# Small matrix products of a chunked recurrence, issued over column quarters of the array instead of halves

## The diff under test

`from_state` and `from_scores` issue each product four times, for 32 steps each, in place of twice for 64. `gain` issues each product twice, for the first 32 and the last 16 of the 48 weight columns, in place of once for all 48. `first_scores`, `coefs` and `scores` stay as they are, and so does every other engine.

```diff
 HALVES = slice(0, P // 2), slice(P // 2, P)
+QUARTERS = tuple(slice(i * P // 4, (i + 1) * P // 4) for i in range(4))
...
                 for p in range(NP_):
                     for half in range(2):
                         at = slice(p * PD + half * D, p * PD + (half + 1) * D)
-                        mm = pe.matmul(bank[half * HP:half * HP + D, at], k_end[u][:, 2 * p + half, 0:D], vr[u][:, at],
-                                       start=True, stop=True)
+                        for d0, d1 in ((0, P // 4), (P // 4, D)):
+                            mm = pe.matmul(bank[half * HP + d0:half * HP + d1, at], k_end[u][:, 2 * p + half, d0:d1],
+                                           vr[u][:, at], start=True, stop=True)
                 mm.then_inc(gain_mm, 1)
...
                 for p in range(NP_):
-                    for rows in HALVES:
+                    for rows in QUARTERS:
                         mm = pe.matmul(bank[rows, p * PD:(p + 1) * PD], rT[u][:, p, rows], state[u][:, p, :],
                                        start=p == 0, stop=False, skip_group_check=True)
                 mm.then_inc(state_mm, 1)
...
                         h = 2 * p + half
-                        for rows in HALVES:
+                        for rows in QUARTERS:
                             mm = pe.matmul(bank[rows, h * D:(h + 1) * D], sc[:, half * NP_ + p, rows],
                                            vr[u][:, h * D:(h + 1) * D], start=False, stop=h == H - 1,
                                            skip_group_check=True)
```

## The program it belongs to

```python
for t in range(S):                                  # B, H, S, D = 2, 8, 768, 48
    kt, vt, rt = k[:, :, t], v[:, :, t], r[:, :, t]
    cur = np.einsum('bhd,bhe->bhde', u[None] * kt, vt)
    y[:, :, t] = np.einsum('bhd,bhde->bhe', rt, state + cur)
    state = w[None, :, :, None] * state + np.einsum('bhd,bhe->bhde', kt, vt)

# second: a normalized two-layer network on the rows of y, 384 -> 1536 -> 384
x = x + np.maximum(layer_norm(x) * g_ln @ w_ch1, 0.0) @ w_ch2
# third: each row goes through one of 8 experts, 384 -> 1024 -> 384
out[b, s] = p[e] * (np.maximum(x[b, s] @ w1[e], 0.0) @ w2[e])
```

## Where the time went without the edit

| what | value |
|---|---|
| time, median of 3 | 384.45 us |
| span of the profiled execution, its own time | 382.3 us |
| TensorE matmul (PE) busy | 370.8 us, 97%, 3056 records |
| TensorE weight load (PEld) busy | 338.3 us, 88%, 3056 records |
| VectorE (DVE) busy | 283.7 us, 74% |
| ScalarE (ACT) busy | 155.2 us, 41% |
| GpSimd (POOL) busy | 137.6 us, 36% |
| mean granted TensorE clock | 0.995 |
| records of L967 (`gain`), L976 (`from_state`), L986 (`from_scores`) | 160, 160, 320 |

### One profiled run, no edit

How to read it: one execution, slowest core, us unless ns; L and a number is a source line. 1 busy time by engine, 2 the same in 40 slices (tenths; PEclk the granted TensorE clock), 3 DMA queues, 4 the chain that set the end, 5 groups by cost and what they waited for, 6 DMA issues and landing times.

```text
span 382.3 us, 8854 instructions
## 1 busy us (share of the span) xinstructions
PE 370.8 (97%) x3056; PEld 338.3 (88%) x3056; DVE 283.7 (74%) x630; ACT 155.2 (41%) x281; POOL 137.6 (36%) x114
## 2 busy tenths in 40 slices
PE   8899999999999999999999999999999999999992
PEld 6799999999999999999999556899999999999981
DVE  7898898888999897889878568798536853647440
ACT  6547303213311230331441353468525852555520
POOL 2999792921760560100004007213332233223231
PEclk9999999999999999999999999999999999999998
DMA  7997903301701610500047574898975197101011
GB/s 203 326 315 216 315 22 110 116 21 34 210 2 42 179 40 24 183 3 21 22 151 243 157 286 145 295 358 287 335 259 174 45 306 275 34 22 47 23 47 42
DMA packets 32925, 56.72 MB, mean 148 GB/s; under 512 B 3293, under 2 KB 20483, under 8 KB 32752
## 3 DMA queue, kind: packets, MB, share of 16 engines
q1 hardware_dynamic: 30576, 49.84, 40.2%
q0 software_dynamic: 2304, 6.30, 5.5%
HBM read 51.41 MB, written 5.51 MB: 149 GB/s over the span
## 4 chain that ended last, share of the span: by engine, by line
PE 90%; DVE 5%; issue 1%; DMA 1%; ACT 1%; POOL 0%; SPq 0%; POOLq 0%; DVEq 0%; ACTq 0%
PE bank L1050 18%; PE bank L938 7%; PE bank L940 7%; PE bank L939 7%; PE bank L1382 5%; PE bank L1354 5%; PE bank L1390 5%; PE bank L1386 5%; PE bank L1358 5%; PE bank L1361 5%; PE bank L1371 3%; PE bank L1283 3%; PE bank L955 3%; PE bank L1260 3%; PE bank L986 2%; PE bank L976 2%
## 5 line engine op out<-in xcount | busy, mean ns | idle before, releaser
L1050 PE MATMUL bank<-xnT_hi,parts 128*128 128x256 f32 x432 | 64.9, 286 | 0.6 <-issue 0.3
L1694 DVE SCALAR_TENSOR_TENSOR stage<-stage 128x384 f32<-128x384 f32 x81 | 59.2, 778 | 0.7 <-DMA stage<-in_gate_rows 0.6
L1050 PEld LDWEIGHTS bank<-xnT_hi,parts 128*128 128x128 f32 x432 | 56.8, 191 | 1.6 <-ACT xnT_hi L727 0.5
L734 ACT ACTIVATE parts<-bank 128x512 fp32r<-128x512 f32 x36 | 21.4, 595 | 88.1 <-PE bank L1050 88.0
L668 POOL DMA_INDIRECT out_y<-late x14 | 20.5, 1462 | 93.9 <-DVE late L1982 93.9
L938 PE MATMUL bank<-parts 128*128 128x384 f32 x144 | 49.3, 342 | 0.0
L940 PE MATMUL bank<-parts 128*128 128x384 f32 x144 | 48.2, 335 | 0.0
L939 PE MATMUL bank<-parts 128*128 128x384 f32 x144 | 48.2, 334 | 0.0
L816 ACT ACTIVATE parts<-stage (+1 forms) x32 | 46.1, 1485 | 0.7 <-DMA stage<-in_w 0.7
L1951 DVE TENSOR_TENSOR parts<-stage,parts x24 | 41.1, 1755 | 4.9 <-ACT parts L816 4.2
L1050 PE MATMUL bank<-xnT_lo,parts 128*128 128x256 f32 x216 | 37.4, 283 | 0.0
(11 more groups left out here) (257 smaller groups left out, 730.4 us busy)
## 6 DMA issues: line engine op xcount, KB each, us to landing
stage<-in_w SPq DMA_DIRECT2D x36, 768.0 KB, 6.7
stage<-in_w_ch SPq DMA_DIRECT2D x6, 768.0 KB, 8.2
arena<-in_k_t SPq DMA_DIRECT2D x12, 224.0 KB, 4.8
arena<-in_r_t SPq DMA_DIRECT2D x12, 224.0 KB, 4.1
arena<-in_v_rows SPq DMA_DIRECT2D x12, 192.0 KB, 4.5
arena<-in_k_rows SPq DMA_DIRECT2D x12, 192.0 KB, 3.7
x_rows<-stage SPq DMA_DIRECT2D x12, 192.0 KB, 1.9
arena<-in_r_rows SPq DMA_DIRECT2D x10, 192.0 KB, 3.9
```

The lines of the kernel that those rows point to most:

```text
L734: act.activation(hT_hi[:, 2 * q:2 * q + 2, :].rearrange("p a t -> p (a t)"), bk[6 + q % 2][:], ACT.Relu).then_inc(h_hi_ready, 1)
L1050: mm = pe.matmul(acc, w[:, k, at], x[:, k, :], start=start and k == 0, stop=stop and k == KD - 1, skip_group_check=first and q == 0)
L1694: dve.scalar_tensor_tensor(spent[n % NSPENT], x2[t % 2], 1.0, wgr[e], ALU.mult, ALU.mult, accum_out=lg[:, t, e:e + 1]).then_inc(s_spent, 1)
```

## On the chip

New time over old: 1.0079, so slower.

The changed kernel takes 387.13 us (median of 7, 385.31 to 387.72) beside 383.56 us for the kernel before on the same chips. The ratio is 1.0079, interval 1.0052 to 1.0106: slower by 0.8%, some 3.0 us by that ratio and 3.6 us between the two medians. The profiled execution is one of the shorter ones (385.69 us, span 383.8 us, clock 0.993), so its span is only 1.5 us over the 382.3 us of before.

What follows compares the result with a forecast made beforehand. TensorE, busy 370.8 of 382.3 us, was taken to bound the kernel. Longer masked-score and update groups added between +1.8 and +6.4 us, likeliest about +4.5, with products from the state unchanged; forecast 389.0 us, range 385.3 to 392.6.

Steps and rivals of the forecast that it cites:

- TensorE bounds the chunk products: Three touched groups, 1.96 us a chunk, ten times: TensorE's chain runs back to back, so gains or losses move the end one for one.
- The pace of a group follows the width of its weight loads: Masked scores and state updates: load width, hardly streaming columns, sets the pace; 29 ns at 64 columns, 23 ns at 48.
- a straight line: Line through 48 and 64 columns: 16 ns per 32-wide load, 10 ns per 16-wide; +1.8 us over ten chunks.
- a floor of 20 ns a load: Floor read at L1202: masked scores 1.28 us a chunk, updates 0.64 us; +6.4 us over ten chunks.
- Products from the state cost the same: L976, 0.68 us a chunk: held by streaming at 42 ns a record; quarters come at 21 ns and cost the same.
- The rival that the forecast named: Loads into quarters overlap; masked scores 0.65 us, updates 0.3 us, end near 381 us; chance 0.12 for faster by over 0.3%.

## Afterwards

### Why the forecast time held and its reasons did not

**Main cause.** The narrow products run faster, by 2.7 us over the kernel, and TensorE loses more than that waiting for its own instructions. They reach it in 16 KB packets of 256. With quarters a chunk is a whole packet's worth and runs through in 1.7 us, but at the eight gaps past the start, in four profiles, the next packet was usable only 2.9 to 3.7 us after TensorE had crossed the boundary between the two blocks before. The profiled execution has three gaps of 2.35, 1.49 and 1.60 us, exact multiples of 256 entries apart; the chain of waits names them "issue". The second and third cost 3.6 us with the 0.25 us lost around each, the first puts the next chunk 1.0 us later, and the shorter products give 2.7 us back: +1.9 us at the end of the chunks, of which the profiled spans still differ by 1.5. When dense products were put between the two chunks on TensorE and VectorE and the first two updates left whole, no wait for instructions over 0.3 us remained, and quarters took 383.29 us beside 384.91 us for halves in that order. What makes the first packet late is open: it started 4.7 us after the crossing, the others 0.8 and 0.7 us after. The Trainium skill, "Runtime: NRT & Kernel Launch", section "Instruction fetch mechanics", says that instructions are refilled in 16 KiB blocks of 256, which the traces bear out, and that the issue rate hides the fetch, which this case contradicts with those three gaps.

**The rest, from the 1.5 us between the profiled spans to the measured 3.0.** The profiled execution is 1.4 us shorter than the median of its kernel, so its ledger can't hold the whole. Part of what makes the others longer is the clock. A second profile of the same kernel, at 386.76 us, shows the granted clock at 0.5, the 1.2 GHz level, from about 19 us on, just after a gap of 1.89 us in which TensorE had nothing to do, and that costs an estimated 1.5 to 1.7 us. Two of the seven timed executions have the same mean clock of 0.990, at 387.13 and 387.72 us. Two more, at 387.3 and 387.56 us, have mean clocks of 0.993 and 0.996 and no trace; what made them long stays open.

**TensorE bounds the chunk products, and what they gain or lose moves the end: right.** The chain runs through them in both kernels, and their ledger gives +1.9 us where the end of the last chunk moved by 1.84.

**The pace of a group follows the width of its weight loads, by a straight line or down to a floor of 20 ns a load, so that more loads make the groups longer: wrong.** This is the step that failed. The forecast had the masked scores at 1.04 to 1.28 us a chunk and the updates at 0.42 to 0.64; they took 0.68 and 0.34. Loads of 32 columns come 11 ns apart, so 64 of them (0.68 us) take less than the 32 loads of 64 columns did at 29 ns (0.92 us). The floor was read from two 16-wide loads in a row, and a run of two is no rate. A line drawn through 48 and 64 columns did not hold at 32. The likely reason, argued and not tried by itself, is that loads and products in four quarters overlap more than in two halves; "TensorEngine Tiling (Array Packing)" in the Trainium skill, section "Key Properties", says that different tiles can run loads and matmuls in parallel, and the 11 ns agree with it.

**Products from the state cost the same: right.** 0.68 us before, 0.66 to 0.69 after.

**The rival that the forecast named, that loads into different quarters overlap and the groups fall to 0.65 and 0.3 us: right on the groups, wrong on the end.** The groups fell to 0.68 and 0.34 us, but the kernel did not end at 381 us, because of the late instructions.

**The time, 389.0 us in a range of 385.3 to 392.6, with 387.13 measured: held by luck.** A slowdown of 4.5 us was forecast from longer groups. What came was shorter groups and late instructions, and the prediction had no term for the number of instructions, though the change doubles it in the touched groups.

### What to carry to other kernels

Before splitting products into more and narrower ones, count the instructions of the burst, matmuls and weight loads, against 256, and compare the time that 256 of them take with the 2.9 to 3.7 us seen here from the crossing of one boundary to the next block being usable: a burst that is faster than that may wait where a boundary falls in it. It is no sharp limit. At the start of the kernel, with busy DMA engines, a block that lasted 4.9 us was followed by a gap, and in the order with dense products between the chunks one of 2.3 us was not. Adding or removing a few instructions ahead of the burst moves the boundary. Putting long products between the bursts hid the refill here, once VectorE followed the same order. Split all neighbouring groups to the same width or none: with only the products of masked scores over quarters, they kept 1.0 of 2.4 us.

### What had not been expected of the hardware

- A change of tile width inside a chunk costs 0.14 to 0.15 us: the masked scores took 0.82 us over quarters behind products over halves and 0.68 behind products over quarters; over halves they took 1.07 behind quarters and 0.92 behind halves. The update of a second chunk, over its whole 48 columns, took 0.49 us behind quarters and 0.36 behind halves. The Trainium skill, "TensorEngine Tiling (Array Packing)", section "Key Properties", says that a change of tiling mode drains the engine; these numbers fit it.
- The same burst has no gap in the second pass of a loop. In the kernel with the full change, group 3 is the second pass over the code of group 2; its pair of chunks holds 512 matmuls and weight loads, two blocks' worth, and takes 3.52 us with no gap. Between 108 and 155 us not one packet moves on q8, while TensorE runs 1222 entries, so that code was already there.
- The clock can fall after a gap of under 2 us: about 1 us after the end of gaps of 2.44, 1.89 and 1.75 us it went to the lower level for 3.4 us, three times with the same estimated loss of 1.7 us; after the gaps of the first profiled execution (2.35, 1.49, 1.60 us) it did not. What decides between the two was not tried.
